# Normalised y of units 6 to 31: from a TensorE transposition to a store in DRAM, loads in 32x32 blocks and a VectorE transposition

## The chip, the cores and the metric

The kernel runs on one core of a Trainium2 chip. The metric is the device time of one execution in microseconds (us). Engines: PE is TensorE, DVE VectorE, ACT ScalarE, POOL GpSimd, and SP, which here only issues DMAs.

## The reference

Three layers follow each other: linear attention with a normalisation by the root mean square, a mixer of low rank with a channel network (u, then h = relu(u w_ch1) w_ch2), and a gated network. The change lies between the first and the second.

```python
kv = np.einsum('bhsd,bhse->bhde', k, v)
out = np.einsum('bhsd,bhde->bhse', q, kv)
rms = np.sqrt(np.mean(out * out, axis=-1, keepdims=True) + 1e-06)
y = out / rms                      # times g_norm
x = (y * g_norm).transpose(0, 2, 1, 3).reshape(B, S, H * D)
u = x + (x.transpose(0, 2, 1) @ U @ V).transpose(0, 2, 1)
ch = np.maximum(u @ w_ch1, 0.0) @ w_ch2
x2 = u + ch                        # then the gated network on x2
```

B = 8 batches, S = 576 rows, 8 heads of 64, d = 512, d_ff of the channel network 2048, rank 32.

## The kernel before

**Units and tiles.** Attention works in 32 units `m`: four pairs of heads (`HP`) of each of the 8 batches, unit `m` being pair `m % 4` of batch `m // 4`. The first five units stand alone at the start. From then on attention is woven into the up projection u w_ch1, whose tile `t` is batch `t`: 56 steps `k` of six matmuls each (`up_step`, 128x288 outputs; a product is three matmuls of high and low parts, a Strassen-like scheme with 7 products `idx`). Unit `m = 4 (t + 1) + r` lies on the steps `k = 14 r + at_` of tile `t`, so that u of batch `t + 1` is being made while batch `t` is projected. `hook(k)` gives `r` and `at_`.

**One unit, by its step `at_`** (`attention_step` on TensorE, the `up_tile` functions on the others). At 1 VectorE sums the squares (`sums`), at 2 ScalarE takes the root and VectorE normalises y in place (`normalise`), at 3 ScalarE makes the high part of y (`y_high`), at 4 VectorE the low part (`y_low`, `y_hl`), at 6 VectorE transposes q of the next unit in 32x32 blocks (`q_transposed`; q was loaded into `q_blk` in such an order that blocks suffice). After step 7 (`LOW`) TensorE forms a = U y (`low_rank`, five matmuls of 256 columns); ScalarE and VectorE split a at 7 and 8. After step 10 (`UT`) TensorE transposes the five 128x128 tiles of y with the identity, and adds V a to them in PSUM (`u_transposed`, two matmuls of 256 and 320 columns, semaphore `s_ut`); ScalarE multiplies by g_norm on the way into `x_raw` (`u_evacuated`, `s_uev`). After step 13 (`ATT`) TensorE does attention of unit `m + 1` and k'v of unit `m + 2`; ScalarE evacuates y of `m + 1` and squares it.

**The start of a tile.** The up projection needs seven forms of u of its batch: four as they are, four sums and differences (`x_sum`, indices 1, 2, 6, 4), each split into a high (`x_high`, ScalarE) and a low part (`x_low`, VectorE, `s_xlo`). Difference 2 needs all four units. Here the order is written out by hand: `X_HIGH_AT` and `X_HIGH_THEN` say after which steps ScalarE makes the high parts, `X_LOW_THEN` and the `k in (...)` lines the same for VectorE. TensorE's step of index `idx` waits for `x_low` of `idx`, and its low-rank product for `y_low`.

**Queues.** All engines work in the order of the program. SP issues the loads and stores in one queue: per unit, in `load_next(m + 2)`, three loads of k, two of v and four of q blocks, in `store_u` a quarter of u into DRAM, in `store_h` two stores of h, 576 KB each.

After the up projection come the down projection and the gated network, which the change does not touch.

Of the kernel before, what the change touches and what calls it, by code (L numbers as in the profile page):

```python
# [10 lines left out]
P = 128  # L11
# [43 lines left out]
WARM = 12  # L55
NXT = 3
# [26 lines left out]
def build(nc, q, k, v, g_norm, U, V, w_ch1, w_ch2, w_in, g_ln, w_sg, b_sg, w_out, out):  # L83
    uT_dram = nc.dram_tensor("uT_scratch", [P, DC, NT], F32, kind="Internal").ap()
    hT_dram = nc.dram_tensor("hT_scratch", [P, FC, NT], F32, kind="Internal").ap()
    x2T_rows = nc.dram_tensor("x2T_scratch", [D, NT], F32, kind="Internal").ap()
# [44 lines left out]
    y_hl = at("y_hl", [P, NJ, 2, P], F32R)  # L131
    a_aug = at("a_aug", [P, P], F32R)
# [91 lines left out]
    with ExitStack() as ctx:  # L224
# [18 lines left out]
        s_a, s_ut = sem("a_done"), sem("uT_done")  # L243

# [34 lines left out]
        block = ctx.enter_context(nc.Block())  # L279

# [65 lines left out]
        def _(sp):  # L346
            def load_kv(b, a, m, slot):
# [10 lines left out]
                sp.dma_start(k_raw[slot][0:ST, JM, :, :], x[:, :, SM:S, :].rearrange("o h p d -> p (o h) d")).then_inc(s_k[m % HP], 16)  # L358
                x = rows(v, b)[:, 2 * a:2 * a + 2]
                sp.dma_start(v_raw[slot][:, :, 0:JM, :].rearrange("p h j d -> p h (j d)"),  # L360
                             x[:, :, 0:SM, :].rearrange("o h (p j) d -> p (o h) (j d)", j=JM)).then_inc(s_v[m % HP], 16)
                sp.dma_start(v_raw[slot][0:ST, :, JM, :], x[:, :, SM:S, :].rearrange("o h p d -> p (o h) d")).then_inc(s_v[m % HP], 16)

# [8 lines left out]
            def load_q_blocks(m):  # L372

                if m == HP + 1:
                    sp.wait_ge(s_qt, 2 * m)
                else:
                    sp.wait_ge(s_qtr, m - HP - 1)
                for i in range(P // XB):
                    h, o = 2 * (m % HP) + i // 2, XB * (i % 2)
                    sp.dma_start(q_blk[XB * i:XB * (i + 1), :].rearrange("p (b i) -> p b i", i=XB),  # L380
                                 q[m // HP, h, :, o:o + XB].rearrange("(b j) i -> j b i", j=XB)).then_inc(s_qb, 16)

            def load_next(n):
                if n < UNITS:
                    load_kv(n // HP, n % HP, n, 0)
                    load_q_blocks(n)

            def store_u(b, r):

                sp.wait_ge(s_uev, HP * b + r + 1)  # L390
# [72 lines left out]
            sp.wait_ge(s_uev, B * HP)  # L463
# [246 lines left out]
        def _(act):  # L710
# [64 lines left out]
            def x_high(t, par, idx):  # L775

                if idx in (1, 2, 4, 6):
                    act.wait_ge(s_t, 4 * t + (1, 2, 4, 3)[(1, 2, 4, 6).index(idx)])
                else:
                    act.wait_ge(s_uev, HP * t + (2 if idx == 0 else HP))  # L780
# [57 lines left out]
            X_HIGH_AT = (26, 34, 53)  # L838
# [198 lines left out]
        def _(dve):  # L1037
# [52 lines left out]
            def x_sum(t, par, idx):  # L1090

                raw = x_raw[par]
                if idx == 1:
                    dve.wait_ge(s_uev, HP * t + 2)
                    ins = nc.vector.tensor_tensor(raw[:, 1], raw[:, 4], raw[:, 0], ALU.subtract)
                elif idx == 2:
                    dve.wait_ge(s_uev, HP * (t + 1))
# [76 lines left out]
            def up_tile(t, par, first=False, end=False):  # L1174
                for k in range(5 if first else 0, STEPS):
# [7 lines left out]
                    elif at_ == 2:  # L1183
                        normalise(m)
                    elif at_ == 4:
                        y_low(m)
                    elif at_ == 6 and m + 1 < UNITS:
                        q_transposed(m + 1)
# [8 lines left out]
                    if k == 26:  # L1197
                        x_sum(t + 1, 1 - par, 1)
                    if k in (33, 53):
                        x_low(t + 1, 1 - par, (33, 53).index(k))  # L1200
                    if k in (52, 54, 55):
                        x_sum(t + 1, 1 - par, {52: 2, 54: 6, 55: 4}[k])
# [263 lines left out]
        def _(pe):  # L1466
# [56 lines left out]

            def low_rank_first(m):
# [47 lines left out]
            def attention_step(k, t, first):  # L1572
# [8 lines left out]
                elif at_ == UT:  # L1581
                    if m + 1 < UNITS:
                        pe.wait_ge(s_kvsb, 2 * (m + 2))
                    u_transposed(m, BX)
# [216 lines left out]
```

## Time and profile before

| | us |
|---|---|
| median of 3 runs | 1282.54 |
| lowest and highest | 1282.05 and 1283.24 |
| the profiled execution | 1282.34 |
| its span in the trace | 1280.6 |
| TensorE busy | 1262.7 (99%) |
| VectorE busy | 817.5 (64%) |
| ScalarE busy | 540.9 (42%) |

The attention units that the change speaks of lie between about 60 and 460 us. A timeline row gives start and duration in us, engine, line of the kernel, operation, output and inputs, count, and in brackets how long the engine was idle before it and who ended that. Matmuls are pipelined: the starts tell how long a matmul holds TensorE, the durations overlap. Operations of VectorE and ScalarE overlap their neighbours by up to 0.1 us in the same way.

### The profile page before, as it was taken

What the parts mean: (1) busy time and instruction counts of PE and PEld (TensorE: products, weight loads), DVE (VectorE), ACT (ScalarE), POOL (GpSimd) and SP (SyncE); (2) the same over time, 40 slices, a digit from 0 to 9 for tenths busy, and PEclk for the clock granted to TensorE, in tenths of its full rate; (3) what the DMA queues carried; (4) which work ended last, traced back from release to release, by engine and by line L of the source; (5) the groups of instructions that cost most, each with busy time, mean ns of one, the idle gap of its engine ahead of it and who ended that gap; (6) DMA issues with size and microseconds to landing.
All of it is one profiled execution on the core that took longest, in us unless ns stands there. A gap on an engine that the chain in (4) does not pass through costs nothing.

```text
span 1280.6 us, 21517 instructions
## 1 busy us (share of the span) xinstructions
PE 1262.7 (99%) x8343; PEld 1221.7 (95%) x8343; DVE 817.5 (64%) x1189; ACT 540.9 (42%) x859; POOL 103.9 (8%) x108
## 2 busy tenths in 40 slices
PE   7899999999999999999999999999999999999998
PEld 7899999999999999999999999999899898998997
DVE  5876465555546468998888888976544535436343
ACT  4664454545444445554544445544222312223120
POOL 5230000000000000000000000002202112022000
PEclk9999999999999999999999999999999999999999
DMA  9765555655555476482644537362333241240321
GB/s 213 209 167 157 150 158 157 173 163 157 149 158 157 133 239 225 168 285 94 213 149 146 196 131 258 102 181 54 101 71 75 66 103 56 67 119 25 57 58 42
DMA packets 285366, 178.63 MB, mean 139 GB/s; under 512 B 197456, under 2 KB 255840, under 8 KB 285296
## 3 DMA queue, kind: packets, MB, share of 16 engines
q1 hardware_dynamic: 281136, 172.52, 46.5%
q0 software_dynamic: 1600, 4.56, 1.3%
q8 instruction: 46, 0.75, 0.2%
q10 hardware_dynamic: 2560, 0.59, 0.2%
q14 instruction: 24, 0.20, 0.0%
HBM read 109.47 MB, written 66.06 MB: 137 GB/s over the span
## 4 chain that ended last, share of the span: by engine, by line
PE 94%; DMA 2%; DVE 2%; POOL 1%; issue 1%; SPq 0%; ACT 0%; ACTq 0%; DVEq 0%; POOLq 0%
PE ps L1471 28%; PE ps L1473 28%; PE ps L1472 28%; PE ps L1492 3%; PE ps L1503 2%; PE ps L1476 2%; PE ps L1511 1%; DMA w_raw<-in_moe_w_ch 1%; PE ps L1749 1%; PE ps L1752 1%; DMA q_raw<-in_q 1%; PE ps L1522 1%; DMA hb<-hT_scratch 1%; PE ps L1505 0%; POOL w_raw L667 0%
## 5 line engine op out<-in xcount | busy, mean ns | idle before, releaser
L1471 PE MATMUL ps<-x_hi,w 128*128 128x288 f32 x896 | 268.0, 299 | 3.9 <-DVE x_lo L1115 2.5
L1472 PE MATMUL ps<-x_lo,w 128*128 128x288 f32 x896 | 264.3, 295 | 0.0
L1473 PE MATMUL ps<-x_hi,w 128*128 128x288 f32 x896 | 263.9, 295 | 0.0
L1471 PE MATMUL ps<-r_hi,w_hi 128*128 128x384 f32 x672 | 224.6, 334 | 0.0
L1473 PE MATMUL ps<-r_hi,w_lo 128*128 128x384 f32 x672 | 224.5, 334 | 0.0
L1472 PE MATMUL ps<-r_lo,w_hi 128*128 128x384 f32 x672 | 224.5, 334 | 0.0
L909 ACT ACTIVATE r_hi<-hb 128x768 fp32r<-128x768 f32 x168 | 142.6, 850 | 166.2 <-PE ps L1473 161.6
L1471 PEld LDWEIGHTS ps<-x_hi,w 128*128 128x128 f32 x896 | 168.2, 188 | 6.7 <-DVE x_lo L1115 3.3
L1473 PEld LDWEIGHTS ps<-x_hi,w 128*128 128x128 f32 x896 | 168.5, 188 | 0.0
L1472 PEld LDWEIGHTS ps<-x_lo,w 128*128 128x128 f32 x896 | 168.4, 188 | 0.0
L1261 DVE TENSOR_TENSOR r_lo<-hb,r_hi 128x768 fp32r<-128x768 f32 x120 | 114.6, 957 | 29.2 <-ACT r_hi L909 29.1
L1471 PEld LDWEIGHTS ps<-r_hi,w_hi 128*128 128x128 f32 x672 | 126.1, 188 | 0.3 <-DVE r_lo L1259 0.3
L1472 PEld LDWEIGHTS ps<-r_lo,w_hi 128*128 128x128 f32 x672 | 126.1, 188 | 0.0
L1473 PEld LDWEIGHTS ps<-r_hi,w_lo 128*128 128x128 f32 x672 | 126.1, 188 | 0.0
L792 ACT ACTIVATE h_st<-ps 128x576 f32<-128x576 f32 x128 | 81.5, 648 | 54.1 <-PE ps L1473 49.9
L1126 DVE TENSOR_TENSOR h_st<-ps,h_st 128x576 f32<-128x576 f32 x96 | 72.0, 751 | 46.3 <-PE ps L1473 45.9
L1408 DVE SCALAR_TENSOR_TENSOR vs<-ps,glcol,bias_bc 128x576 f32<-128x576 f32 x32 | 26.1, 816 | 88.0 <-PE ps L1752 88.0
L1471 PE MATMUL ps<-ws_hi,vn_hi 128*128 128x288 f32 x256 | 75.7, 296 | 0.7 <-DVE ws_hi L1442 0.7
L1471 PE MATMUL ps<-x_hi,wu_hi 128*128 128x288 f32 x256 | 75.8, 296 | 0.0
L1473 PE MATMUL ps<-x_hi,wu_lo 128*128 128x288 f32 x256 | 75.5, 295 | 0.0
L1473 PE MATMUL ps<-ws_hi,vn_lo 128*128 128x288 f32 x256 | 75.4, 295 | 0.0
L1472 PE MATMUL ps<-ws_lo,vn_hi 128*128 128x288 f32 x256 | 75.4, 294 | 0.0
(164 smaller groups left out, 2340.6 us busy)
## 6 DMA issues: line engine op xcount, KB each, us to landing
hT_scratch<-h_st SPq DMA_DIRECT2D x64, 576.0 KB, 4.6
hb<-hT_scratch SPq DMA_DIRECT2D x24, 1536.0 KB, 7.4
uT_scratch<-x_raw SPq DMA_DIRECT2D x32, 288.0 KB, 2.3
x_st<-uT_scratch SPq DMA_DIRECT2D x24, 384.0 KB, 3.6
x2T_scratch<-x_st SPq DMA_DIRECT2D x24, 384.0 KB, 6.2
x_raw<-x2T_scratch SPq DMA_DIRECT2D x8, 1152.0 KB, 5.6
xt_in<-x2T_scratch SPq DMA_DIRECT2D x144, 64.0 KB, 2.5
k_raw<-in_k SPq DMA_DIRECT2D x64, 128.0 KB, 4.0
```

Of the source, the lines that this page charges most:

```text
L792: nc.scalar.activation(h_st[:, g % 2, :, {0: 0, 1: 3, 2: 1, 6: 2}[idx], :], ps[:, o:o + 2, 0:SH], ACT.Copy).then_inc(s_cp, 1)
L909: nc.scalar.activation(r_hi[:, n % RING], piece(h_source(i), q_), ACT.Relu if i in (3, 6) else ACT.Copy).then_inc(s_hhi, 1)
L1126: nc.vector.tensor_tensor(c, ps[:, o:o + 2, 0:SH], c, ALU.add).then_inc(s_ad, 1)
L1261: ins = nc.vector.tensor_tensor(lo, x, hi, ALU.subtract)
L1408: nc.vector.scalar_tensor_tensor(vs[:, c % 2, :].rearrange("p (a m) -> p a m", a=2), us_tile(c), glcol[:, c:c + 1], bias_bc[:].rearrange(" ...
L1471: mm(dst, ws[0], xs[0], start=first, stop=False, skip_group_check=chained)
L1472: mm(dst, ws[0], xs[1], start=False, stop=False, skip_group_check=chained)
L1473: return mm(dst, ws[1], xs[0], start=False, stop=last, skip_group_check=chained)
L1476: return mm(dst, src, identF[:], is_transpose=True, start=start, stop=stop)
L1492: ins = mm(ps[:, bx, at_:at_ + P], k_raw[n][:, j], v_raw[n][:, :, j, :], start=(j == 0), stop=(j == NJ - 1))
L1503: ins = mm(ps[:, bx, j * P:(j + 1) * P], qT[:, j], kv[:], start=True, stop=True)
L1511: ins = mm(ps[:, bn_, 0:2 * P], U_aug[:, j], y_hl[:, j], start=(j == 0), stop=(j == NJ - 1))
```

## The change

From unit 6 on (`YB = HP + 2`) the transposition of y leaves TensorE:

- SP stores normalised y (320 KB) in DRAM (`store_y`, `s_yst`), between the loads of k and of v of unit `m + 2`. Then it loads it back in the block order that q has (`load_y_blocks`, four DMAs, `s_yb`), into `q_blk`, the buffer of the q blocks. The q blocks of unit `m + 2` are loaded into it once VectorE has transposed y of unit `m` (`s_ytr`). The evacuation of the next unit's attention into `y` waits for the store.
- TensorE makes V a alone (`u_low_rank`), ScalarE evacuates it with g_norm as before.
- VectorE transposes the blocks of y into `yT` (`y_transposed`) and adds `yT` times g_norm to `x_raw` (`u_completed`, `s_ux`), both at step 12 of the unit (`YT`). All who waited for `s_uev` because they read u wait for `s_ux` (`wait_u`): the store of u, the sums and the high parts. TensorE's wait before attention stays at `s_uev`.
- `q_transposed` moves from step 6 to step 3, ahead of `y_low`. The high parts and sums that waited for u move back by one or two steps: 26 to 27, 53 to 54 on ScalarE, and on VectorE difference 2 from step 52 to 54, low part 1 from 53 to 54, sum 6 from 54 to 55.

```diff
+            def store_y(m):
+                sp.wait_ge(s_y, m + 1)
+                sp.dma_start(y_rows[m % 2].rearrange("(j p) f -> p j f", p=P), y[:]).then_inc(s_yst, 16)
+
+            def load_y_blocks(m):
+                sp.wait_ge(s_yst, 16 * (m - YB + 1))
+                sp.wait_ge(s_qtr, min(m + 1, UNITS - 1) - HP)
+                for i in range(P // XB):
+                    sp.dma_start(q_blk[XB * i:XB * (i + 1), :].rearrange("p (b i) -> p b i", i=XB),
+                                 y_rows[m % 2, 0:S, XB * i:XB * (i + 1)].rearrange("(b j) i -> j b i", j=XB)).then_inc(s_yb, 16)
...
             def load_next(n):
+                m = n - 2
                 if n < UNITS:
-                    load_kv(n // HP, n % HP, n, 0)
+                    load_k(n // HP, n % HP, n, 0)
+                if m >= YB:
+                    store_y(m)
+                if n < UNITS:
+                    load_v(n // HP, n % HP, n, 0)
+                if m >= YB:
+                    load_y_blocks(m)
+                if n < UNITS:
                     load_q_blocks(n)
...
             def attn_copy(m, bx, by, y=y, units=0):
                 act.wait_ge(s_out, 2 * m + 1)
+                if m > YB:
+                    act.wait_ge(s_yst, 16 * (m - YB))
...
-            X_HIGH_AT = (26, 34, 53)
+            X_HIGH_AT = (27, 34, 54)
...
+            def y_transposed(m):
+                dve.wait_ge(s_yb, 64 * (m - YB + 1))
+                nc.vector.transpose(yT[:], q_blk[:]).then_inc(s_ytr, 1)
+
+            def u_completed(m, r, par):
+                dve.wait_ge(s_ytr, m - YB + 1)
+                dve.wait_ge(s_uev, m + 1)
+                i = 0 if r < 2 else 3
+                x = x_raw[par][:, i:(5, 6)[r // 2]:(4, 2)[r // 2], r % 2, :]
+                nc.vector.scalar_tensor_tensor(x, yT[:].rearrange("p (a m) -> p a m", a=2), gcol[:, 0:1], x, ALU.mult, ALU.add).then_inc(s_ux, 1)
...
+            def u_low_rank(m, bx):
+                pe.wait_ge(s_alo, m + 1)
+                uT = uT_flat(bx, NJ * P)
+                for cols in (slice(0, 2 * P), slice(2 * P, S)):
+                    mm(uT[:, cols], a_aug[:], V_aug[:, cols], start=True, stop=True).then_inc(s_ut, 1)
```

TensorE's order around the end of one unit's stage `UT`, before:

```order
L1473 MATMUL ps<-x_hi,w_0_55 128x288
L1476 MATMUL ps<-identF,y 128x128 x2
L1522 MATMUL ps<-V_aug,a_aug 128x256
L1476 MATMUL ps<-identF,y 128x128 x3
L1522 MATMUL ps<-V_aug,a_aug 128x320
L1471 MATMUL ps<-x_hi,w_0_55 128x288
```

and of the change:

```order
L1536 MATMUL ps<-x_hi,w_0_55 128x288
L1592 MATMUL ps<-V_aug,a_aug 128x256
L1592 MATMUL ps<-V_aug,a_aug 128x320
L1534 MATMUL ps<-x_hi,w_0_55 128x288
L1535 MATMUL ps<-x_lo_79,w_0_55 128x288
```

The five transpositions are gone from each of 26 units; both V products stand together.

VectorE's order at the start of a tile, before (`x_raw<-x_raw` are the sums and differences, the first of them difference 2; `ssum` belongs to the tile's first unit):

```order
L1099 TENSOR_TENSOR x_raw_80<-x_raw_80 128x576
L1126 TENSOR_TENSOR h_st<-ps,h_st 128x2x288
L1115 TENSOR_TENSOR x_lo_78<-x_raw_80,x_hi 128x576
L1102 TENSOR_TENSOR x_raw_80<-x_raw_80 128x576
L1106 TENSOR_TENSOR x_raw_80<-x_raw_80 128x576
...
L1044 RECIPROCAL rstd<-stdv 128x10
L1047 TENSOR_TENSOR y<-y,rstd 128x640
L1115 TENSOR_TENSOR x_lo_78<-x_raw_80,x_hi 128x576
L1051 TENSOR_TENSOR y_hl<-y,y_hl 128x5x128
L1115 TENSOR_TENSOR x_lo_78<-x_raw_80,x_hi 128x576
L1131 STREAM_TRANSPOSE qT<-q_blk 128x576
```

and of the change:

```order
L1179 STREAM_TRANSPOSE yT<-q_blk 128x576
L1187 SCALAR_TENSOR_TENSOR x_raw_81<-yT,gcol,x_raw_81 128x2x288
L1142 TENSOR_TENSOR x_raw_81<-x_raw_81 128x576
L1158 TENSOR_TENSOR x_lo_79<-x_raw_81,x_hi 128x576
L1145 TENSOR_TENSOR x_raw_81<-x_raw_81 128x576
L1149 TENSOR_TENSOR x_raw_81<-x_raw_81 128x576
...
L1087 RECIPROCAL rstd<-stdv 128x10
L1090 TENSOR_TENSOR y<-y,rstd 128x640
L1158 TENSOR_TENSOR x_lo_79<-x_raw_81,x_hi 128x576
L1174 STREAM_TRANSPOSE qT<-q_blk 128x576
L1094 TENSOR_TENSOR y_hl<-y,y_hl 128x5x128
```

Difference 2 has moved behind the `h_st` addition and the two new operations, and q's transposition from behind `y_low` (`y_hl<-y,y_hl`) to ahead of it.

SP's order over one unit, before:

```order
L392 DMA uT_scratch<-x_raw_80 128x2x288
L400 DMA hT_scratch<-h_st 256x1x576 x2
L355 DMA k_raw<-in_k 128x4x64 x2
L358 DMA k_raw<-in_k 64x2x64
L360 DMA v_raw<-in_v 128x2x256
L362 DMA v_raw<-in_v 64x2x64
L380 DMA q_blk<-in_q 32x18x32 x4
```

and of the change:

```order
L433 DMA uT_scratch<-x_raw_80 128x2x288
L441 DMA hT_scratch<-h_st 256x1x576 x2
L367 DMA k_raw<-in_k 128x4x64 x2
L370 DMA k_raw<-in_k 64x2x64
L385 DMA y_scratch<-y 128x5x128
L374 DMA v_raw<-in_v 128x2x256
L376 DMA v_raw<-in_v 64x2x64
L392 DMA q_blk<-y_scratch 32x18x32 x4
L413 DMA q_blk<-in_q 32x18x32 x4
```

Five DMAs are added; the q blocks come last and, in the change, behind two more waits.

## Rows read from the trace of the kernel before

**Rows 1.** The page, chain of work that ended last, share of the span by engine
```profile
PE 94%; DMA 2%; DVE 2%; POOL 1%; issue 1%; SPq 0%; ACT 0%; ACTq 0%; DVEq 0%; POOLq 0%
```

**Rows 2.** Timeline, TensorE, stage UT of one unit (start, duration, engine, line, operation)
```profile
113.47 0.38 PE L1476 MATMUL ps<-identF,y 128*128 128x128 f32 x2
113.61 0.37 PE L1522 MATMUL ps<-V_aug,a_aug 128*128 128x256 f32 x1
113.81 0.49 PE L1476 MATMUL ps<-identF,y 128*128 128x128 f32 x3
114.06 0.39 PE L1522 MATMUL ps<-V_aug,a_aug 128*128 128x320 f32 x1
114.29 0.29 PE L1471 MATMUL ps<-x_hi,w 128*128 128x288 f32 x1
```

**Rows 3.** Timeline, TensorE, low-rank product of a tile's last unit and the product behind
```profile
154.97 0.76 PE L1511 MATMUL ps<-y_hl,U_aug 128*128 128x256 f32 x5
155.57 0.30 PE L1471 MATMUL ps<-x_hi,w 128*128 128x288 f32 x1
```

**Rows 4.** Timeline, TensorE, before and after the low-rank product of a tile's first unit
```profile
169.67 0.29 PE L1473 MATMUL ps<-x_hi,w 128*128 128x288 f32 x1
...
170.98 0.29 PE L1472 MATMUL ps<-x_lo,w 128*128 128x288 f32 x1
```

**Rows 5.** Timeline, VectorE, around the start of that tile
```profile
160.43 0.75 DVE L1126 TENSOR_TENSOR h_st<-ps,h_st 128x576 f32<-128x576 f32 x1
161.10 0.75 DVE L1115 TENSOR_TENSOR x_lo<-x_raw,x_hi 128x576 fp32r<-128x576 f32 x1
...
166.46 0.76 DVE L1115 TENSOR_TENSOR x_lo<-x_raw,x_hi 128x576 fp32r<-128x576 f32 x1 [0.89 <-ACT x_hi L783]
...
167.38 0.82 DVE L1047 TENSOR_TENSOR y<-y,rstd 128x640 f32<-128x640 f32 x1
...
169.01 0.83 DVE L1051 TENSOR_TENSOR y_hl<-y,y_hl 128x640 fp32r<-128x640 f32 x1
...
170.80 0.77 DVE L1131 STREAM_TRANSPOSE qT<-q_blk 128x576 f32<-128x576 f32 x1
```

**Rows 6.** Timeline, ScalarE, the same stretch
```profile
162.26 0.60 ACT L733 ACTIVATE y<-ps 128x512 f32<-128x512 f32 x1 [0.24 <-PE ps L1503]
163.66 0.28 ACT L737 ACTIVATE y<-ps 128x128 f32<-128x128 f32 x1 [0.80 <-PE ps L1492]
163.97 0.74 ACT L748 ACTIVATE sq<-y 128x640 f32<-128x640 f32 x1
164.62 0.45 ACT L728 ACTIVATE kv<-ps 64x64 f32<-64x64 f32 x2
165.20 0.65 ACT L792 ACTIVATE h_st<-ps 128x576 f32<-128x576 f32 x1
165.75 0.68 ACT L783 ACTIVATE x_hi<-x_raw 128x576 fp32r<-128x576 f32 x1
```

**Rows 7.** Timeline, SP's issues over one unit (the duration is that of the issue)
```profile
99.98 0.38 SPq L392 DMA_DIRECT2D uT_scratch<-x_raw  x1
102.32 1.24 SPq L400 DMA_DIRECT2D hT_scratch<-h_st  x2
103.82 2.17 SPq L355 DMA_DIRECT2D k_raw<-in_k  x2
...
106.80 0.60 SPq L360 DMA_DIRECT2D v_raw<-in_v  x1
...
111.83 1.96 SPq L380 DMA_DIRECT2D q_blk<-in_q  x4
```

**Rows 8.** DMA issues, 60 to 460 us: count, KB each, median us to landing
```profile
uT_scratch<-x_raw SPq DMA_DIRECT2D x27, 288.0 KB, 2.3
q_blk<-in_q SPq DMA_DIRECT2D x100, 72.0 KB, 2.4
k_raw<-in_k SPq DMA_DIRECT2D x50, 128.0 KB, 4.3
v_raw<-in_v SPq DMA_DIRECT2D x25, 256.0 KB, 3.0
```

More of the change, by code:

```diff
@@ L55 @@
 WARM = 12
+YB = HP + 2
+YT = 12
 NXT = 3
@@ L85, in build @@
     hT_dram = nc.dram_tensor("hT_scratch", [P, FC, NT], F32, kind="Internal").ap()
+    y_rows = nc.dram_tensor("y_scratch", [2, NJ * P, P], F32, kind="Internal").ap()
     x2T_rows = nc.dram_tensor("x2T_scratch", [D, NT], F32, kind="Internal").ap()
@@ L131, in build @@
     y_hl = at("y_hl", [P, NJ, 2, P], F32R)
+    yT = at("yT", [P, S], F32, offset=cursor[0] - 2 * NJ * P * 4 + NJ * P * 4)
     a_aug = at("a_aug", [P, P], F32R)
@@ L243, in build @@
         s_a, s_ut = sem("a_done"), sem("uT_done")
+        s_yst, s_yb, s_ytr, s_ux = sem("y_stored"), sem("y_blocks_loaded"), sem("y_transposed"), sem("uT_complete")
         s_qsb, s_qb, s_qtr = sem("qT_ready"), sem("q_blocks_loaded"), sem("q_blocks_transposed")
@@ L279, in build, with wait_u @@
         block = ctx.enter_context(nc.Block())
+        def wait_u(eng, m):
+            if m < YB:
+                eng.wait_ge(s_uev, m + 1)
+            else:
+                eng.wait_ge(s_ux, m - YB + 1)
         def rows(t, b):
@@ L346, in _, with load_k @@
         def _(sp):
-            def load_kv(b, a, m, slot):
+            def load_k(b, a, m, slot):
                 if m > HP:
@@ L358, in load_kv, with load_v @@
                 sp.dma_start(k_raw[slot][0:ST, JM, :, :], x[:, :, SM:S, :].rearrange("o h p d -> p (o h) d")).then_inc(s_k[m % HP], 16)
+            def load_v(b, a, m, slot):
                 x = rows(v, b)[:, 2 * a:2 * a + 2]
@@ L362, in load_kv @@
                 sp.dma_start(v_raw[slot][0:ST, :, JM, :], x[:, :, SM:S, :].rearrange("o h p d -> p (o h) d")).then_inc(s_v[m % HP], 16)
+            def load_kv(b, a, m, slot):
+                load_k(b, a, m, slot)
+                load_v(b, a, m, slot)
+            def store_y(m):
[7 more added lines that the diff above has]
+                                 y_rows[m % 2, 0:S, XB * i:XB * (i + 1)].rearrange("(b j) i -> j b i", j=XB)).then_inc(s_yb, 16)
             def load_q(b, a, m, slot):
@@ L375, in load_q_blocks @@
                     sp.wait_ge(s_qt, 2 * m)
+                elif m - 2 < YB:
+                    sp.wait_ge(s_qtr, m - HP - 1)
                 else:
-                    sp.wait_ge(s_qtr, m - HP - 1)
+                    sp.wait_ge(s_ytr, m - 2 - YB + 1)
                 for i in range(P // XB):
@@ L461, in up_steps @@
                 sp.wait_ge(s_p, STEPS * t + k)
-            sp.wait_ge(s_uev, B * HP)
+            wait_u(sp, B * HP - 1)
             for r in range(HP):
@@ L779, in x_high @@
                 else:
-                    act.wait_ge(s_uev, HP * t + (2 if idx == 0 else HP))
+                    wait_u(act, HP * t + (2 if idx == 0 else HP) - 1)
                 if idx > 1 and not (isinstance(t, int) and t == 0):
@@ L1093, in x_sum @@
                 if idx == 1:
-                    dve.wait_ge(s_uev, HP * t + 2)
+                    wait_u(dve, HP * t + 1)
                     ins = nc.vector.tensor_tensor(raw[:, 1], raw[:, 4], raw[:, 0], ALU.subtract)
                 elif idx == 2:
-                    dve.wait_ge(s_uev, HP * (t + 1))
+                    wait_u(dve, HP * (t + 1) - 1)
                     dve.wait_ge(s_t, 4 * t + 1)
@@ L1184, in up_tile @@
                         normalise(m)
+                    elif at_ == (6 if first and r == 0 else 3) and m + 1 < UNITS:
+                        q_transposed(m + 1)
                     elif at_ == 4:
                         y_low(m)
-                    elif at_ == 6 and m + 1 < UNITS:
-                        q_transposed(m + 1)
+                    elif at_ == YT and m >= YB:
+                        y_transposed(m)
+                        u_completed(m, r, 1 - par)
                     elif at_ == LOW + 1:
@@ L1196, in up_tile @@
                         w1_low(2 * g + 2 + W1_LOW_AT[g > 0].index(at_))
-                    if k == 26:
+                    if k == 27:
                         x_sum(t + 1, 1 - par, 1)
[L1199 to L1202, printed above, removed]
+                    if k == 33:
+                        x_low(t + 1, 1 - par, 0)
+                    if k == 54:
+                        x_sum(t + 1, 1 - par, 2)
+                        x_low(t + 1, 1 - par, 1)
+                    if k == 55:
+                        x_sum(t + 1, 1 - par, 6)
+                        x_sum(t + 1, 1 - par, 4)
             up_tile(0, 0, first=True)
@@ L1583, in attention_step @@
                         pe.wait_ge(s_kvsb, 2 * (m + 2))
-                    u_transposed(m, BX)
+                    if m < YB:
+                        u_transposed(m, BX)
+                    else:
+                        u_low_rank(m, BX)
                 elif at_ == ATT and m + 1 < UNITS:
```

2 lines of the change are left out of this document (1 added, 1 removed).

## The prediction

> **What bounds the kernel now.** I read the chain of work that ended last first: 94% of the span is TensorE [rows 1], so whatever leaves TensorE in the covered stretch shortens the run, as long as nobody else makes it wait. Then the timeline of TensorE at three places of one attention unit. At the transposition of y [rows 2] look at the starts alone, because the matmuls overlap: from 113.47 (first transposition) to 114.29 (next product of the up projection) the stage holds the engine for 0.82 us. The low-rank product of y [rows 3] is five matmuls of 256 columns in 155.57 - 154.97 = 0.60, so 0.12 each. At the first low-rank product of a tile [rows 4] the last product before it starts at 169.67, so it was due at 169.80 and would have ended at 170.40; products run at their full pace again from 170.85 (170.98 less one 0.133). So there TensorE already loses 0.45 to y_low, once a tile. From 154.97 to 169.80 is an ordinary unit: 14.83 us. Of it 14 steps of six products at 0.133 are 11.2, the low-rank product 0.60 and the transposition 0.82, which leaves 2.21 for attention. Third, VectorE and ScalarE about the start of a tile [rows 5, 6], which is where they work closest to their limit. Last, SP's issues and the landing times [rows 7, 8], since the change sends y through DRAM.
>
> **What is removed.** 26 units x 5 transpositions. After the change the stage holds two matmuls of the same kind as in [rows 3], 256 and 320 columns: 0.12 + 0.15 = 0.27. Saved 0.82 - 0.27 = 0.55 a unit, 26 x 0.55 = **14.4 us**. The least it can be is the starts of the transpositions alone [rows 2]: (113.61 - 113.47) + (114.06 - 113.81) = 0.39, 10.1 us. I take 0.55, since matmuls of one kind follow each other without a gap in [rows 3]. A unit now lasts 14.28 on TensorE.
>
> The Trainium skill (VectorE: DVE Perf Modes, Rules for kernel authors) speaks against this change: a 128x128 transposition belongs on TensorE where PSUM is an acceptable target, and The three transpose paths gives it 390 ns there (bf16). By that figure 26 x 5 x 0.39 = 51 us would be saved, an estimate from the page; the rows, with starts 0.07 to 0.08 apart, say 10 to 14, and they decide.
>
> **What VectorE gets.** Per unit a second block transposition, 0.77 [rows 5], and an add of 128x576, for which I take a 0.75 addition of that size [rows 5]; with hand-overs of 0.04 it is 1.6 us. In an ordinary unit both fall behind step 12, where VectorE waits for the squares of the next unit; that gap holds them, at no cost. The first unit of a tile is different. Times from here on are from the start of the tile, 169.80 - 8 x 0.80 = 163.40. Step 53's products are ready at -2.21 - 1.60 + 0.20 = -3.61. Then in VectorE's order, a 576-wide operation following the last at 0.67 [rows 5]: addition -3.61, y's transposition from -2.94 ready at -2.13, the add ready at -1.33, difference 2 (needs all of u) ready at -0.53. Before, it stood one place ahead of the addition at 160.43, so began at 159.76 and was ready at -2.84. ScalarE's x_high of index 2 waits for it, and now holds the h_st copy, the evacuation of y, the squares, the kv copies and the next h_st copy behind it. Spaced as in [rows 6], that is by their durations less the 0.1 by which neighbours overlap, these are 0.57 + 0.55 + 0.50 + 0.32 + 0.65 + 0.40 + 0.55 = 3.54, so x_high 3 starts at 3.01 and is ready at 3.73. Before, it started at 165.75, which is 2.35. VectorE's x_low 3 thus moves from 3.06 (166.46) to 3.73. Behind it y_low came 2.55 later (169.01); now x_low 3, the reciprocal, the normalisation, x_low 4 and q's transposition, which is moved ahead of y_low, stand before it: 0.67 + 0.25 + 0.74 + 0.67 + 0.69 = 3.02, again durations less the overlap of 0.08. y_low ends at 7.58 instead of 6.44, and TensorE waits for exactly that: **1.14 more at each of six tile starts, 6.8 us**. The seventh, before the last tile, has no attention in front of it: difference 2 is ready at 1.68, x_low 1 at 2.35 and x_low 2 at 4.36, wanted at 1.60 and 3.20. With 0.16 to restart each time that is 0.91 + 0.41, **1.3 us**, where before there was none.
>
> **What SP and the DMAs get.** One block buffer now serves y and q in turn, so a loop closes over each unit. VectorE's transposition of y frees the buffer; SP issues four loads of q blocks (2.00), the store of u (0.42), the two stores of h (1.28) and the k loads (106.80 - 103.82 = 2.98) [rows 7]; then the store of y, which has to land; then four loads of y blocks, the last issued 1.47 after the first and landed 2.4 later [rows 7, 8]; then the transposition, 0.77. Without the landing of the store this is 11.32, with 0.12 for three hand-overs 11.44. No row shows a store of y. The nearest: the v load, which stands at the same place of the queue behind k and lands after 3.0; the u store, of 288 KB where y has 320, after 2.3 with idle queues [rows 8]; above it the k loads, 4.3. I take 3.0, the v load's, for its place in the queue: the loop lasts **14.44, 0.16 longer than TensorE's 14.28**. The first unit of a tile has room, since TensorE waits there anyway; the other three add up their lag, which moves difference 2 at the next tile start one for one: 6 tiles x 3 x 0.16 = **2.9 us**. The v loads, queued behind the y store now, are due one unit later and have time. The copy of the next unit's attention into y waits for the store, which lands some 6 us earlier.
>
> The Trainium skill (DMA: Bandwidth & Descriptors, Anatomy of one DMA) puts a transfer at about 2.0 us plus its bytes at 436 GB/s, a fit for the software path: 2.75 for this store, an estimate by which the loop would be 14.19, no bound, and the run 2.9 us shorter than I forecast. No row here shows such a store.
>
> **The sum.** -14.4 + 6.8 + 1.3 + 2.9 = -3.4. The profiled span 1280.6 becomes 1277.2, its own time 1282.34 becomes 1278.9; against the median of 1282.54, 0.2 higher, **1279.1**, and I say 1279.
>
> **Rivals.** (1) *The loop is short.* With a landing of 2.3 to 2.8 it lies under 14.28: -6.3, 1276. It goes with my forecast in sign; for it stands the u store's 2.3. (2) *The loop eats the gain.* Every us on the loop costs 18 us of run, so the balance is fine: at 14.63 (landing 3.2, or a little more for each k issue behind a longer backlog) the sum is 0. From 14.48 to 14.77 the time is within 0.2% of before: 1280 to 1285, middle 1282.5. A saving of 0.39 in place of 0.55 ends here too. (3) *The loop binds, slower than before.* One mechanism: the store of y stands behind 1152 KB of h and 288 KB of k, and lands as the slowest of these do. At 3.7 the loop is 15.14, 0.86 over: 15.5 in place of 2.9, so +9.2, 1292; at the k loads' 4.3 it would be 1303. It decides from a loop of 14.77, a landing of 3.35. For it: k's 4.3 in the same queue, and DMAs that carry 608 KB more a unit; against it: v's 3.0 right behind k. (4) *The tile starts cost nothing*, because x_low and the squares find a slack that I don't see: -14.4 + 2.9, 1271. Against it: [rows 4] shows TensorE waiting for y_low already, so any delay of it must show.
>
> **How the numbers follow.** 0.2% is 2.6 us, about what a measurement of this kernel can tell from no change. Forecast (loop 14.3 to 14.48) 0.27, rival 1 0.18, rival 4 0.05: faster 0.50. Rival 2: same 0.20. Rival 3: slower 0.30, being steep and open upwards. The range leaves out rival 4 and the far end of rival 3: 1275 to 1292; the forecast's own is 1276 to 1280.
>
> **What would show it.** In the profile after: 30 transpositions of y where 160 were, and 0.27 between the first V product and the next up product; the first low-rank product of a tile waiting for y_low by some 1.1 us more; x_high 2 standing before difference 2; y's block transposition waiting for its DMA by 0.1 to 0.5 us, growing from the second to the fourth unit of a tile and gone in the first. If these waits are over 1 us, rival 3 holds; if there are none, rival 1. I am wrong if ordinary units show TensorE waiting elsewhere, or if the issues of SP take other times than in [rows 7].

## The result, and the profile after

Four runs of the changed kernel gave a median of 1307.17 us (1306.23 to 1307.85); as many of the kernel before gave 1282.3 (1281.53 to 1283.24) on the same chip. The ratio is **1.019, with an interval of 1.0175 to 1.0211: slower by 25 us**. The forecast was 1279, its range ended at 1292; rival 3, the loop that binds, is what came. The profiled span is 1306.1 us where it was 1280.6.

The page of the changed kernel, chain of work that ended last, share of the span by engine; its counterpart is [rows 1]:

```profile
PE 68%; DMA 11%; SPq 10%; DVE 6%; issue 2%; ACT 1%; POOL 1%; DVEq 0%; POOLq 0%; ACTq 0%
```

TensorE's 94% are 68%: DMAs, SP and VectorE hold 27% of the chain. TensorE has less to do, as meant. Timeline of TensorE, stage UT of one unit, the counterpart of [rows 2]:

```profile
115.78 0.43 PE L1592 MATMUL ps<-V_aug,a_aug 128*128 128x256 f32 x2
116.04 0.30 PE L1534 MATMUL ps<-x_hi,w 128*128 128x288 f32 x1
```

The stage holds the engine for 116.04 - 115.78 = 0.26, where it was 0.82. Who is waited for instead, by the waits of the changed kernel from 60 to 500 us (total, times, longest):

```profile
DVE yT L1179 <- DMA q_blk<-y_scratch: 60.1, 21, 5.5
...
ACT x_hi L826 <- DVE x_raw L1142: 47.8, 7, 8.8
...
PEld ps L1534 <- DVE x_lo L1158: 16.5, 8, 3.4
...
PEld ps L1574 <- DVE y_hl L1094: 11.2, 10, 1.7
```

VectorE's transposition of y waits for its blocks in 21 of 26 units. That delays u, and with the last unit of a tile difference 2, then the high part, the low part, and TensorE, which waits up to 3.4 us for `x_lo` at the start of a tile. Timeline of VectorE, the transposition in three units in a row (in brackets the idle time before it and who ended that):

```profile
264.44 0.78 DVE L1179 STREAM_TRANSPOSE yT<-q_blk 128x576 f32<-128x576 f32 x1 [2.56 <-DMA q_blk<-y_scratch]
...
281.14 0.78 DVE L1179 STREAM_TRANSPOSE yT<-q_blk 128x576 f32<-128x576 f32 x1 [4.99 <-DMA q_blk<-y_scratch]
...
297.91 0.78 DVE L1179 STREAM_TRANSPOSE yT<-q_blk 128x576 f32<-128x576 f32 x1 [5.49 <-DMA q_blk<-y_scratch]
```

They are 16.70 and 16.77 us apart. Timeline of SP, the issues between the first two (start, duration of the issue), which answers to [rows 7]:

```profile
265.24 1.94 SPq L413 DMA_DIRECT2D q_blk<-in_q  x4
267.23 0.50 SPq L433 DMA_DIRECT2D uT_scratch<-x_raw  x1
267.82 1.24 SPq L441 DMA_DIRECT2D hT_scratch<-h_st  x2
269.10 2.70 SPq L367 DMA_DIRECT2D k_raw<-in_k  x2
271.84 0.73 SPq L370 DMA_DIRECT2D k_raw<-in_k  x1
272.62 0.59 SPq L385 DMA_DIRECT2D y_scratch<-y  x1
...
277.33 1.94 SPq L392 DMA_DIRECT2D q_blk<-y_scratch  x4
281.95 1.94 SPq L413 DMA_DIRECT2D q_blk<-in_q  x4
```

This is the loop of the prediction, closed on itself. The queue issues without a pause from 265.24 to the store of y at 272.62. Then, but for the v loads, it waits for the store to land, until 277.33, which is 4.71 us after the store was issued. 3.81 later the blocks are there. DMA landings of the changed kernel, 60 to 490 us (count, KB each, median us), beside [rows 8]:

```profile
hT_scratch<-h_st SPq DMA_DIRECT2D x55, 576.0 KB, 4.6
y_scratch<-y SPq DMA_DIRECT2D x26, 320.0 KB, 3.7
uT_scratch<-x_raw SPq DMA_DIRECT2D x27, 288.0 KB, 2.7
q_blk<-y_scratch SPq DMA_DIRECT2D x104, 72.0 KB, 2.4
...
k_raw<-in_k SPq DMA_DIRECT2D x50, 128.0 KB, 4.3
v_raw<-in_v SPq DMA_DIRECT2D x25, 256.0 KB, 3.2
```

From the timelines of SP and VectorE I took all 23 loops from the transposition at 86.42 to that at 456.76, between starts. Means beside the terms of the prediction:

| part of the loop | predicted | measured |
|---|---|---|
| transposition, q blocks, u, h, up to the issue of k | 4.51 | 4.81 |
| issue of k, up to the store of y | 2.98 | 3.45 (3.20 to 4.06), of it 3.34 for the issue itself |
| store of y, up to the issue of its blocks | 3.00 | 3.81 (2.85 to 5.11) |
| blocks, up to the next transposition | 3.95 | 4.03 |
| **the loop** | **14.44** | **16.10** |

A tile of four units lasts (439.98 - 117.72) / 5 = 64.45 us, which is four loops. Before it was 4 x 14.83 + 0.45 = 59.8. The loop that ends in the first unit of a tile is as long as the others: 15.64, 16.01, 16.77, 15.63, 16.11 and 15.62, in the mean 15.96.

### The profile page after: what moved, and what is told of

Its sections match the earlier page's. It is cut to its first block, busy times and chain, and to the rows that moved or that the text cites. A ratio compares the mean times of both kernels' runs of the same rounds, so it can differ in the third digit from the quotient of the medians.

```text
span 1306.1 us, 21516 instructions
## 1 busy us (share of the span) xinstructions
PE 1256.9 (96%) x8213; PEld 1211.2 (93%) x8213; DVE 858.2 (66%) x1241; ACT 537.9 (41%) x859; POOL 103.9 (8%) x108
## 4 chain that ended last, share of the span: by engine, by line
PE 68%; DMA 11%; SPq 10%; DVE 6%; issue 2%; ACT 1%; POOL 1%; DVEq 0%; POOLq 0%; ACTq 0%
PE ps L1534 22%; PE ps L1536 21%; PE ps L1535 21%; DMA y_scratch<-y 5%; DMA q_blk<-y_scratch 3%; SPq L367 3%; SPq L413 2%; SPq L392 2%; DMA w_raw<-in_moe_w_ch 2%; SPq L441 1%; DVE yT L1179 1%; SPq L370 1%; DVE x_lo L1158 1%; PE ps L1555 1%; PE ps L1822 1%
## 5 line engine op out<-in xcount | busy, mean ns | idle before, releaser
L1534 PE MATMUL ps<-x_hi,w 128*128 128x288 f32 x896 | 271.7, 303 | 22.2 <-DVE x_lo L1158 17.0
L1536 PE MATMUL ps<-x_hi,w 128*128 128x288 f32 x896 | 266.0, 297 | 0.0
L1534 PEld LDWEIGHTS ps<-x_hi,w 128*128 128x128 f32 x896 | 170.2, 190 | 27.4 <-DVE x_lo L1158 19.7
L1536 PEld LDWEIGHTS ps<-x_hi,w 128*128 128x128 f32 x896 | 170.7, 191 | 0.0
L1471 DVE SCALAR_TENSOR_TENSOR vs<-ps,glcol,bias_bc 128x576 f32<-128x576 f32 x32 | 26.1, 817 | 89.0 <-PE ps L1825 89.0
```

The costliest lines, as they stand in the source:

```text
L1471: nc.vector.scalar_tensor_tensor(vs[:, c % 2, :].rearrange("p (a m) -> p a m", a=2), us_tile(c), glcol[:, c:c + 1], bias_bc[:].rearrange(" ...
L1534: mm(dst, ws[0], xs[0], start=first, stop=False, skip_group_check=chained)
L1536: return mm(dst, ws[1], xs[0], start=False, stop=last, skip_group_check=chained)
```

## The experiments

**Is the price of the transpositions right? (e1)** The kernel before, from unit 6 on without the five transpositions; u then lacks y.

```diff
                 for js in ((0, 1), (2, 3, 4)):
-                    for i, j in enumerate(js):
-                        transpose(uT[:, j * P:(j + 1) * P], y[:, j], i == 0)
+                    if m < HP + 2:
+                        for i, j in enumerate(js):
+                            transpose(uT[:, j * P:(j + 1) * P], y[:, j], i == 0)
...
-                    mm(uT[:, cols], a_aug[:], V_aug[:, cols], start=False, stop=True).then_inc(s_ut, 1)
+                    mm(uT[:, cols], a_aug[:], V_aug[:, cols], start=m >= HP + 2, stop=True).then_inc(s_ut, 1)
```

> The kernel before, without the five TensorE transpositions of y in units 6 to 31 and with nothing in their place: u lacks the term y there, so the output is another. It prices the saving alone. By the sum of the prediction 0.55 us a unit, 14.4 us less: 1268. By the starts of the transpositions alone 0.39 a unit, 10.1 less: 1272. If TensorE were not what ends these units, 1282.

Measured: 1270.17 against 1282.78, -12.6 us, ratio 0.99 [0.9884, 0.9917]. TensorE's timeline of this run, stage UT:

```profile
113.18 0.43 PE L1523 MATMUL ps<-V_aug,a_aug 128*128 128x256 f32 x2
113.44 0.30 PE L1471 MATMUL ps<-x_hi,w 128*128 128x288 f32 x1
```

0.26 are left of 0.82, so the saving per unit is as worked out, 14.4 us in 26. Most of what is missing to it is at the tile starts. Waits of this run:

```profile
PEld ps L1471 <- DVE x_lo L1115: 1.7, 7, 0.3
```

These are seven waits, where the kernel before has one of 0.2: a shorter unit meets a low part that comes no earlier. The store and loads of y are not needed for that.

**Is it the way through DRAM? (e2)** The changed kernel without the store and the loads of y; VectorE transposes what is in the buffer, so u is wrong in its part from y, but every operation of the engines is there, in the same order.

```diff
-                if m >= YB:
-                    store_y(m)
...
-                if m >= YB:
-                    load_y_blocks(m)
...
-                if m > YB:
-                    act.wait_ge(s_yst, 16 * (m - YB))
...
-                dve.wait_ge(s_yb, 64 * (m - YB + 1))
+                dve.wait_ge(s_qtr, min(m + 1, UNITS - 1) - HP)
```

> The changed kernel without the store and the loads of y: VectorE transposes whatever lies in the block buffer (q), so u is another; its operations, their order and the wait of the q loads for y's transposition stay. Theory 'the loop over SP and the DMA queue costs the 25 us': 6 us less than before, 1276, because only the tile starts' 8.1 us are left beside the saving of 14.4. Rival 'VectorE's and ScalarE's order at the tile start costs them': above 1295.

Measured: 1276.21 (1275.79 to 1276.39), ratio 0.9947 [0.9931, 0.9964]. All that the engines do in the change is worth -6 to -7; the way through DRAM turns it into +25. From here on one view shows where a run stands: how far the 26 transpositions of y reach, from the first start to the last. The tile `yT` of this run and of the changed kernel (duration ns min/median/max, first and last start):

```profile
L1173 DVE STREAM_TRANSPOSE yT<-q_blk x26: 766/768/769, 86.4 to 450.2; 128x576 f32<-128x576 f32 x26
```

```profile
L1179 DVE STREAM_TRANSPOSE yT<-q_blk x26: 767/778/779, 86.4 to 482.0; 128x576 f32<-128x576 f32 x26
```

The transpositions reach over 395.6 us in the changed kernel and over 363.8 without the round trip, a difference of 31.8, and the spans differ by 1306.1 - 1274.6 = 31.5: the whole loss arises here.

**Is it what stands ahead of the store in the queue? (e3)** The changed kernel, whole, with the two stores of h (1152 KB) moved from ahead of k to behind the loads of the y blocks of the next unit.

```diff
-            def load_next(n):
+            def load_next(n, late=None):
...
                 if m >= YB:
                     load_y_blocks(m)
+                if late:
+                    store_h(*late)
...
-                load_next(m + 3)
+                load_next(m + 3, (t, 0))
                 store_u(t + 1, 1)
-                store_h(t, 1)
```

> The changed kernel, the whole computation, with one thing moved: SP issues the two stores of h of a unit behind the y block loads of the next unit, no longer ahead of the k loads and the store of y. Theory 'the store of y waits in the queue behind h, and the k loads are issued slowly for the same reason': its landing falls from 3.7 to about 2.6, the k issues from 3.5 to 1.9, the loop from 16.1 to about 12.5 to 13.5, below TensorE's 14.28, and the time to 1276 to 1280. Rival 'a store of y lands late by itself, and its loads too': landing stays at 3.5 or more, loop near 15, 1290 or more.

Measured: 1277.86 (1277.05 to 1279.73), ratio 0.9966 [0.9952, 0.998]. **With this one edit the change is faster than the kernel before.** Landings of this run, 60 to 490 us, its waits, and SP in one unit:

```profile
y_scratch<-y SPq DMA_DIRECT2D x26, 320.0 KB, 2.8
...
k_raw<-in_k SPq DMA_DIRECT2D x50, 128.0 KB, 3.0
```

```profile
DVE yT L1176 <- DMA q_blk<-y_scratch: 3.4, 5, 1.2
```

```profile
266.76 1.30 SPq L367 DMA_DIRECT2D k_raw<-in_k  x2
268.11 0.63 SPq L370 DMA_DIRECT2D k_raw<-in_k  x1
268.89 0.49 SPq L385 DMA_DIRECT2D y_scratch<-y  x1
...
272.12 1.94 SPq L392 DMA_DIRECT2D q_blk<-y_scratch  x4
```

The store lands in 2.8 in place of 3.7, k in 3.0 in place of 4.3, and the issue of k takes 2.1 (268.89 - 266.76; 2.0 in the mean) in place of 3.3. The v loads do not answer to the move: they land after 3.2 in both. An ordinary unit is 14.28 long, as computed, and the first of a tile 15.61, a tile 58.45. The loop binds only now and then: the five waits for y blocks lengthen one tile of five by 1.1 us, and this kernel stays 1.7 us above the one without the round trip, which is little more than the noise.

**Does the move alone bring something? (e8)** The same move in the kernel before.

> A control: the kernel before, with only the move of e3, the stores of h behind the v loads of the next unit. In the kernel before nobody waits for k, v or q, so the move should give nothing: 1282.5, within 0.2%. Rival 'the early store of h cost TensorE something by itself, and e3 gained from that': 1279 or less.

Measured: 1283.06, ratio 0.9999 [0.999, 1.0008]: nothing, though the k loads land sooner here too. Landings of this run, 60 to 490 us:

```profile
k_raw<-in_k SPq DMA_DIRECT2D x50, 128.0 KB, 2.8
v_raw<-in_v SPq DMA_DIRECT2D x25, 256.0 KB, 3.0
```

Before the change the queue had time to spare. And beside [rows 8] these two lines tell which landing h acts on: that of k falls from 4.3 to 2.8, that of v is 3.0 with h ahead of it and without.

**Would a queue of its own do? (e4)** The changed kernel with the store of y issued by ScalarE, as soon as y is normalised, so that nothing of SP stands ahead of it.

```diff
                 act.wait_ge(s_y, m + 1)
+                if m >= YB:
+                    act.dma_start(y_rows[m % 2].rearrange("(j p) f -> p j f", p=P), y[:]).then_inc(s_yst, 16)
...
-                if m >= YB:
-                    store_y(m)
```

> The changed kernel, the whole computation, with the store of y issued by ScalarE as soon as y is normalised, so in a queue of its own; the loads of y blocks stay in SP's. Theory 'queue order': the store lands in 2.3 to 3 us and some 3 us earlier in the unit, but the block loads still stand behind h and k; loop about 14.5 to 15, 1282 to 1290. Rival 'the 16 DMA engines are shared, a queue of its own helps nothing': 1305.

Measured: 1304.38 (1303.21 to 1304.56), ratio 1.0166 [1.0149, 1.0183]. Landings and the tile `yT` of this run:

```profile
y_scratch<-y ACTq DMA_DIRECT2D x26, 320.0 KB, 5.3
```

```profile
L1179 DVE STREAM_TRANSPOSE yT<-q_blk x26: 778/778/781, 87.3 to 478.3; 128x576 f32<-128x576 f32 x26
```

The theory had 1282 to 1290; the time is the rival's. In an ordinary unit the store is issued some 3.5 us earlier than in the changed kernel, beside the loads of k, with the stores of h just ahead of it. One, for example, is issued at 252.13, and the y blocks behind it at 258.62. A window of this run from the store on (window, its length, busy time and instructions of PE, PEld, DVE, ACT and POOL, granted clock, DMA share, GB/s):

```profile
252.00:258.00 6.00, 6.00 (x47) 6.00 (x47) 3.93 (x8) 2.09 (x4) 0.00 (x0) 1.00 1.05 315
```

The DMA engines are busy throughout (a share of 1.05), and the landing takes 5.3 in the median in place of 3.7. So most of the head start is lost, and the ordinary loops are about 15.2 long. The loop into the first unit of a tile has no head start at all: y is normalised only 8.5 us after the last transposition there, which is when SP had issued the store as well; now the v loads go out beside it, and these loops are 17.2 to 18.7 long in place of 15.6 to 16.8. A place of its own in a queue does not bring the store past the bytes that were just issued. That the bytes are the cause, and not something else of ScalarE's queue, is the reading of these rows; no run here separates the two.

**How much is the wait for the landing itself? (e6)** The changed kernel, with the y blocks read from the q array, without a wait for the store; the store is still made. u has a wrong part from y.

```diff
-                sp.wait_ge(s_yst, 16 * (m - YB + 1))
...
-                                 y_rows[m % 2, 0:S, XB * i:XB * (i + 1)].rearrange("(b j) i -> j b i", j=XB)).then_inc(s_yb, 16)
+                                 q[m // HP, 2 * (m % HP) + i // 2, :, XB * (i % 2):XB * (i % 2) + XB].rearrange("(b j) i -> j b i", j=XB)).then_inc(s_yb, 16)
```

> The changed kernel, but the loads into the block buffer for y read q from DRAM and don't wait for the store of y, which is still made; u is another. Theory 'it is the wait for the landing that makes the loop long': the loads are issued 1.8 us behind the store in place of 3.7, the loop is 14.2 in place of 16.1, 1278 to 1282. Theory 'it is the bytes queued ahead': the loads now land later behind the store of y and the loads of v, which they no longer let pass; the loop stays over 15, 1290 to 1300.

Measured: 1290.63 (1289.9 to 1291.44), ratio 1.0061 [1.0045, 1.0076]. The tile `yT` of this run:

```profile
L1178 DVE STREAM_TRANSPOSE yT<-q_blk x26: 766/778/779, 85.5 to 463.8; 128x576 f32<-128x576 f32 x26
```

That is the lower end of what the second theory had. In the mean of 23 loops the blocks are issued 2.06 behind the store in place of 3.81, but take 4.85 to arrive in place of 4.03: part of the queued bytes is waited for at the next link. A loop of 15.3 is left, still over 14.28. So the wait for the landing is worth 16.5 us of the run, and 12.8 over the third experiment (e3) remain without it.

**Do the bytes cost the same at another link? (e9)** The third experiment (e3) with the h stores one place earlier, behind the v loads but ahead of the y blocks. SP waits there for the y store to land before it issues the blocks anyway.

```diff
+                if late:
+                    store_h(*late)
                 if m >= YB:
                     load_y_blocks(m)
-                if late:
-                    store_h(*late)
```

> The kernel e3 with the stores of h one place earlier in SP's order: behind the loads of v, ahead of the loads of y blocks. The whole computation. Theory 'every byte queued ahead of any link of the chain store of y - landing - block loads - transposition lengthens the loop': the store lands in 2.8 as in e3, but the blocks, with 1152 KB of h ahead of them, come 5.5 to 6.5 us after their issue in place of 3.9; loop about 15, and by the slope that the run without the wait showed (loop 1.0 over TensorE's unit, 12.7 us over e3) 1286 to 1292. Rival 'h did harm only through the slow landing of the store of y and the slow issue of k': as e3, 1278.

Measured: 1312.02 (1309.84 to 1314.86), ratio 1.0233 [1.0214, 1.0251]. The theory had 1286 to 1292: the direction holds, the size was far underestimated. Landings, and SP in one unit:

```profile
q_blk<-y_scratch SPq DMA_DIRECT2D x104, 72.0 KB, 3.8
```

```profile
256.09 1.33 SPq L385 DMA_DIRECT2D y_scratch<-y  x1
...
258.75 1.25 SPq L443 DMA_DIRECT2D hT_scratch<-h_st  x2
260.10 3.73 SPq L392 DMA_DIRECT2D q_blk<-y_scratch  x4
```

The issue of the four blocks takes 3.73 (3.71 in the mean) where it took 1.94, and the next transposition starts at 266.33, 6.2 after it, where it was 4.0 in the changed kernel. The same 1152 KB cost 2.3 us at this link, and ahead of the store they had cost 0.9 at its landing and 1.3 at the issue of k, so about the same. The rest of the miss is at the tile starts: the store has to wait there for y to be normalised, SP issues h and the blocks only behind it, and these loops are 17.6 to 18.8 long, where the theory had counted on room. The ordinary ones are 14.7 to 16.7. The store itself lands in 3.3, not in the expected 2.8.

**Is the tile start the next bound? (e5)** The third experiment (e3) with q's transposition behind `y_low` in the first unit of a tile (step 5, not 3), to take back the later y_low.

```diff
-                    elif at_ == (6 if first and r == 0 else 3) and m + 1 < UNITS:
+                    elif at_ == (6 if first and r == 0 else 5 if r == 0 else 3) and m + 1 < UNITS:
```

> The kernel e3 (h stores behind the y block loads) with one thing more: in the first unit of each tile VectorE transposes q at step 5, behind y_low, in place of step 3. Theory 'what is left are the tile starts, and q ahead of y_low is 0.69 of the wait there': six tile starts x 0.69 = 4 us less than e3's 1277.9, so 1274, and TensorE's wait for y_low falls from 1.1 to 0.4 at each. Rival 'the y blocks, which wait for that transposition, then come late': as e3 or slower.

Measured: 1277.16 (1276.08 to 1277.82), ratio 0.9951 [0.9937, 0.9964], only 0.7 below the third, which is not clear of the noise, where the theory had 4. Waits of the third experiment and of this one:

```profile
PEld ps L1571 <- DVE y_hl L1091: 6.7, 6, 1.1
```

```profile
PEld ps L1571 <- DVE y_hl L1091: 4.1, 6, 0.7
```

The wait for y_low fell by 2.6 us in six, but the way from the low-rank product to the V product grew from 3.09 to 3.35, because VectorE comes to the split of that product only behind the transposition, a low part and an addition of h_st: the work was only pushed on. The first unit of a tile went from 15.61 to 15.44.

**A version that beats both. (e7)** The last one (e5) with the last unit of each batch left to TensorE, and difference 2 and its high part back at their old steps. 19 units go by VectorE. Whole computation. The core of the edit:

```diff
+def by_dve(m):
+    return m >= YB and m % HP != HP - 1
...
-                if m >= YB:
+                if by_dve(m):
                     store_y(m)
...
-            X_HIGH_AT = (27, 34, 54)
+            X_HIGH_AT = (27, 34, 53)
...
-                    elif at_ == YT and m >= YB:
+                    elif at_ == YT and by_dve(m):
```

> The kernel e5 with the fourth unit of each batch transposed by TensorE again, as before the change, so that difference 2 stands at its old steps (52 to 55 on VectorE, 53 on ScalarE); 19 units by VectorE. Theory 'the rest of the tile starts' cost is the transposition and the add ahead of difference 2': 19 x 0.55 = 10.5 less than before, little at the tile starts, 1272 to 1273; TensorE's wait for y_low as in the kernel before, 0.2. Rival 'x_low comes late at the tile starts anyway, as where the transpositions were only left out': 1.8 more, 1274, no better than e5.

Measured: **1274.28** (1273.46 to 1275.15), ratio **0.9935 [0.9921, 0.9948]**. Waits of this run:

```profile
DVE yT L1186 <- DMA q_blk<-y_scratch: 4.2, 6, 1.1
...
PEld ps L1577 <- DVE y_hl L1101: 1.0, 6, 0.2
```

The wait for y_low is what it was before the change. Seven units less of the saving (3.9 us by 0.55 each) buy back more at the tile starts. That is 1274.3, where the theory had 1272 to 1273 and the rival 1274. The rival's mechanism is not it: TensorE waits 0.2 for x_low at the tile starts, not 1.8. The trace shows where the rest is. The first product of the down projection starts at 495.42 where it started at 505.68 before, 10.3 earlier, so up to there the theory's 10.5 hold. Behind it this run takes 776.2 us where the kernel before takes 774.9; its products wait 1.0 there for the low part of h (`r_lo`), those of the kernel before not at all. The next experiment, with the same division of units, has 776.2 too; the other ten traces have 774.9 to 775.4.

**And is the move of h still needed there? (e10)** The same kernel with the h stores where the change has them.

> The kernel e7 (fourth unit of a batch on TensorE) with the stores of h where the change has them, ahead of k and of the store of y. The whole computation. Theory 'the lag adds up over the units of a tile, and a unit without a loop sets it back': two of the three units lag 1.8 us each, and nothing at difference 2: 1278 to 1286, the clock at its full level throughout. Rival 'the lag is there in full wherever y goes through DRAM': 1295 or more.

Measured: 1282.95 (1279.51 to 1285.1), ratio 0.9993 [0.9982, 1.0004]. Waits:

```profile
DVE yT L1189 <- DMA q_blk<-y_scratch: 39.3, 14, 5.2
```

The loops are 16.1 to 17.6 again (but for the last, 14.2), but each fourth unit has no y to send and lets the queue catch up. The move of h is worth 8.7 us in this form and 29 in the form with all units.

The stretch of the transpositions of y against the span, for five kernels with all 26 units by VectorE, each less that of the third experiment (364.9 and 1276.0):

| kernel | first to last transposition | more | span | more |
|---|---|---|---|---|
| no round trip (e2) | 363.8 | -1.1 | 1274.6 | -1.4 |
| no wait for the store (e6) | 378.3 | 13.4 | 1288.3 | 12.3 |
| store by ScalarE (e4) | 391.0 | 26.1 | 1302.5 | 26.5 |
| the change | 395.6 | 30.7 | 1306.1 | 30.1 |
| h ahead of the blocks (e9) | 395.9 | 31.0 | 1308.1 | 32.1 |

What a run loses, it loses in the loop, to within 1.1 us.

## Why the prediction was wrong

Point by point, by its own steps:

- **What bounds before** and **what is removed**: right. 0.56 less a unit in the trace against 0.55, and the first experiment gives 12.6 us, of which the tile starts had taken 1.7 back. The lower bound of 10.1 wasn't needed. The Trainium skill's 390 ns for such a transposition on TensorE (VectorE: DVE Perf Modes, The three transpose paths) would have made it 51 us; the first experiment says 12.6 / 130 = 0.10 us for each, in a stream of matmuls.
- **What VectorE gets**: right in the place, and nearly in the size. The wait for y_low at a tile start was 1.1 us in six tiles of the second experiment; an ordinary unit was 14.28 in the third. The first unit of a tile was 15.61, which is 0.88 more over an ordinary one than before (15.61 - 14.28 - 0.45), where I had 1.14. The sum of both, with rival 1's short loop, was 1276, and the second experiment gave 1276.2. The scalar-tensor-tensor took 0.82 where I had 0.75 of an addition; no effect of it shows in the 14.28.
- **What SP and the DMAs get**: wrong, and it is the whole miss. The form of the loop was right, and its slope nearly: 18 us of run per us of loop over 14.28 makes 18 x (16.10 - 14.28) = 33 us on top of 1276, 1309, and 1307 came. That it is so near is partly luck. "The first unit of a tile has room" did not hold, the loop is 15.96 long there, where TensorE's own need is 15.61; and the last two loops, with no k loads in them, took 13.3 and 12.0 and gave back 2.2. The length was wrong, 14.44 for 16.10. The step that failed reads "I take 3.0, the v load's, for its place in the queue". The landing was 3.81 in the mean, 0.81 more. The issue of k, taken over as 2.98, came to 3.45, of which some 0.07 is a wait for y to be normalised, and the stretch up to it was 0.30 longer.
- **Why these terms were short**: I took durations from a queue that had time to run dry, and the wrong row for the landing. Before, u was issued at 99.98, h at 102.32 and q at 111.83 [rows 7], with gaps between them. The loop closes these gaps: 288 KB of q, 288 of u, 1152 of h and 288 of k now go out in one piece of 7.4 us, directly ahead of the store. I wrote that piece down as a reason for rival 3 and as "608 KB more a unit", but added no time for it in the sum. The v load was the wrong neighbour: it stands behind h and k as well, but its landing does not answer to h, 3.0 with the stores of h ahead and without, while k's goes from 4.3 to 2.8 (e8). The store of y behaves as k does: the third experiment, which takes 1152 KB from ahead of it, got 2.8. Why v's does not answer stays open, and no run takes away the 288 KB of q and of u alone, so their share of the 3.81 is not shown.
- The Trainium skill's fit (DMA: Bandwidth & Descriptors, Anatomy of one DMA), one for the software path, gave 2.75 for this store. The third experiment shows 2.8, so it holds here once h is out of the way; behind h the median was 3.7, the longest 5.1.
- **Rival 3** had the mechanism and the place right, and the landing of 3.81 lies beyond its point of decision, 3.35. Its price of 1292 at a landing of 3.7 was short because it let the landing grow alone: the issues and waits up to the store grew with it, 0.77 us of loop between them, 14 us of run by its slope. I gave it 0.30 where its own row, k's 4.3 behind the same h stores, spoke louder than the v load's 3.0: the k loads' 4.3 fell to 3.0 in the third experiment and 2.8 in the control (e8) as soon as h was gone from ahead of them. So k's line in [rows 8] already held what h does to the store of y; that it is h's doing only the runs tell (e3, e8).
- **What would show it**: 0.27 in stage UT, the later y_low and x_high 2 ahead of difference 2 were there. The wait of y's transposition, which I put at 0.1 to 0.5 and "over 1 us" for rival 3, was 60.1 us in 21 units, 2.9 each.

## What to carry to other kernels

When a change closes a loop through a DMA queue, add up the bytes that the loop puts directly ahead of the transfer that is waited for, and compare with a row of before only where as many stood ahead of it and where that row is known to answer to them: of two loads behind the same stores of h, one landed 1.5 us later for them and the other not at all. A landing time from a queue with gaps is nearer to the floor than to the middle. And put bulk stores that nobody waits for behind the last link of the loop: that one move made 29 us here, where a queue of its own for the small store made 3.

## What the chip showed beyond that

TensorE's clock fell after long stalls, though not after each. In the profile of the kernel before the granted clock is 1.00 throughout; in that of the changed one it is 0.98 over the units. Windows from 60 to 490 us and of a tile start (window, its length, busy time and instructions of each engine, PEclk, DMA share, GB/s), of the changed kernel:

```profile
60.00:490.00 430.00, 400.05 (x3005) 392.89 (x3004) 273.72 (x428) 203.03 (x400) 14.72 (x8) 0.98 0.71 186
```

```profile
235.00:240.00 5.00, 4.48 (x22) 4.16 (x23) 4.15 (x7) 4.26 (x11) 0.00 (x0) 0.66 0.97 303
```

TensorE's timeline there:

```profile
235.03 0.40 PE L1534 MATMUL ps<-x_hi,w 128*128 128x288 f32 x1 [2.73 <-DVE x_lo L1158]
235.27 0.29 PE L1535 MATMUL ps<-x_lo,w 128*128 128x288 f32 x1
...
236.26 0.44 PE L1535 MATMUL ps<-x_lo,w 128*128 128x288 f32 x1
236.50 0.44 PE L1536 MATMUL ps<-x_hi,w 128*128 128x288 f32 x1
...
239.37 0.29 PE L1536 MATMUL ps<-x_hi,w 128*128 128x288 f32 x1
239.51 0.29 PE L1534 MATMUL ps<-x_hi,w 128*128 128x288 f32 x1
```

After 2.73 us of waiting the products start 0.13 apart for some 0.8 us more, then 0.24 apart up to about 239.0, some 3.3 us; in windows of 1 us the granted clock is 0.50 there (1.2 GHz in place of 2.4). It happened at four of the six tile starts, after waits for `x_lo` of 2.49, 2.73, 3.18 and 3.05 us, at three of them with the first product behind the wait. Each fall is worth some 1.7 us of full-speed work (5 us at 0.66). After a wait of 2.16 it did not happen, nor at a tile start of the run with the store by ScalarE, where the longest was 1.83. The length of the wait does not decide it alone: in the run with h ahead of the blocks (e9) the clock fell after waits of 2.15, 2.56 and 2.23 us, the last time for some 7 us, and not after one of 2.96. Nor are the units the only place: between 15 and 25 us, in the part that all these kernels share, it fell in six of the twelve profiles, that of the change and e2, e4, e5, e6 and e8. I find no cost of it in the time: the loops of SP across the falls, 16.01, 16.77, 15.63 and 15.62, stand beside 15.64 and 16.11 across the two tile starts without one, and TensorE has time to spare while the loop binds. No run here separates the two, so this is read from the trace and not tried. I had not reckoned with it; in a kernel where TensorE is the bound again right after such a stall, it would come on top.

The second thing is the issue itself. The same four block loads took SP 1.94 us without the 1152 KB of h just ahead of them and 3.7 with it, the same three k loads 2.0 and 3.3. So these bytes are paid for twice in such a loop, at the issue and at the landing.
